# Second heads in the other half of the partitions, a swapped copy of v, and one buffer for the second pair's v

**Trace summary.** The page is one execution under the profiler, slowest core; times in us unless marked ns, Lnnn a source line. Parts: engine busy times, 40 slices in busy tenths (PEclk is TensorE's granted clock), DMA queues, the critical chain, the costliest instruction groups (busy, mean ns, idle before and its releaser), DMA issues.

```text
span 578.9 us, 20916 instructions
## 1 busy us (share of the span) xinstructions
PE 504.2 (87%) x9002; PEld 447.5 (77%) x9002; DVE 334.4 (58%) x583; ACT 283.0 (49%) x593; POOL 12.2 (2%) x19
## 2 busy tenths in 40 slices
PE   1778998788897968878869878999999999999996
PEld 1567877676786867767733428999999999999996
DVE  5686477777766767773544127655555555555552
ACT  1553354526354534513431237666656566666653
POOL 8000000000000000000000000000000000000000
PEclk9995589979759897965999997999999999999999
DMA  6884554646353261184079953010101010101001
GB/s 113 147 208 82 153 105 141 120 112 150 62 99 72 56 117 24 25 316 134 15 250 400 371 179 110 0 42 2 41 1 42 1 41 0 41 1 41 24 19 41
DMA packets 119796, 56.37 MB, mean 97 GB/s; under 512 B 102944, under 2 KB 116256, under 8 KB 119328
## 3 DMA queue, kind: packets, MB, share of 16 engines
q1 hardware_dynamic: 116512, 42.54, 29.3%
q10 hardware_dynamic: 3200, 12.58, 6.0%
HBM read 50.38 MB, written 4.72 MB: 95 GB/s over the span
## 4 chain that ended last, share of the span: by engine, by line
PE 53%; DVE 3%; issue 2%; ACT 1%; ACTq 0%; DVEq 0%
PE bank L691 12%; PE bank L693 12%; PE bank L692 12%; PE bank L681 4%; PE bank L630 2%; PE bank L607 2%; PE ybank L473 2%; PE lbank L456 2%; PE bank L543 1%; PE ybank L489 1%; PE bank L589 1%; PE bank L567 1%; PE tbank L412 1%; DVE rk L988 1%; PE bank L663 0%
## 5 line engine op out<-in xcount | busy, mean ns | idle before, releaser
L691 PE MATMUL bank<-wo_high,h_high 128*128 128x384 f32 x384 | 129.5, 337 | 1.7 <-DVE h_low L1153 1.5
L693 PE MATMUL bank<-wo_high,h_low 128*128 128x384 f32 x384 | 128.9, 336 | 0.0
L692 PE MATMUL bank<-wo_low,h_high 128*128 128x384 f32 x384 | 128.9, 336 | 0.0
L456 PE MATMUL lbank<-rk 64*64 64x32 f32 (+1 forms) x3840 | 86.4, 237 | 23.0 <-issue 17.4
L456 PEld LDWEIGHTS lbank<-rk 64*64 64x64 f32 (+1 forms) x3840 | 76.6, 154 | 36.5 <-issue 30.4
L1151 DVE CAST h_high<-h_sq 128x384 fp32r<-128x384 f32 x128 | 46.0, 359 | 96.5 <-PE bank L693 87.7
L900 ACT ACTIVATE h_relu<-bank 128x384 f32<-128x384 f32 x128 | 62.9, 492 | 74.2 <-PE bank L681 73.8
L1009 DVE COPY_PREDICATED aa<-masks,lbank 128x384 f32<-128x384 int32 (+1 forms) x80 | 59.2, 747 | 66.9 <-PE lbank L456 66.5
L988 DVE TENSOR_TENSOR rk<-rk,wl 112x768 f32<-112x768 f32 x80 | 75.9, 955 | 2.4 <-PE lbank L456 2.4
L691 PEld LDWEIGHTS bank<-wo_high,h_high 128*128 128x128 f32 x384 | 72.6, 189 | 3.1 <-issue 2.6
L1153 DVE TENSOR_TENSOR h_low<-h_sq,h_high 128x384 fp32r<-128x384 f32 x128 | 71.5, 559 | 4.5
(11 more groups left out here) (119 smaller groups left out, 457.8 us busy)
## 6 DMA issues: line engine op xcount, KB each, us to landing
w_sb<-in_moe_w_dram ACTq DMA_DIRECT2D x8, 1536.0 KB, 7.7
w_hi<-in_moe_w_dram SPq DMA_DIRECT2D x16, 384.0 KB, 9.0
nat<-in_w_dram SPq DMA_DIRECT2D x64, 72.0 KB, 2.5
nat<-in_r_dram SPq DMA_DIRECT2D x64, 72.0 KB, 2.4
nat<-in_k_dram SPq DMA_DIRECT2D x64, 72.0 KB, 2.4
v_tok<-in_v_dram SPq DMA_DIRECT2D x32, 144.0 KB, 3.0
w_lo<-in_moe_w_dram SPq DMA_DIRECT2D x1, 4608.0 KB, 16.4
out_dram<-o_sb SPq DMA_DIRECT2D x8, 576.0 KB, 3.0
```

Of the source, the lines that this page charges most:

```text
L456: last = nc.tensor.matmul(dst, src[a:b, 1, t0:t0 + rows], mov, start=True, stop=True)
L691: nc.tensor.matmul(acc, hi, wo_high[:, fb, :], start=(fb == 0), stop=False)
L692: nc.tensor.matmul(acc, hi, wo_low[:, fb, :], start=False, stop=False)
L693: last = nc.tensor.matmul(acc, lo, wo_high[:, fb, :], start=False, stop=(fb == NF - 1))
```

**Old kernel.**

- time, median of 3 runs (lowest to highest): 579.86 us (577.55 to 594.32)
- the profiled execution's own time: 580.72 us
- its span: 578.9 us
- TensorE matmul busy: 504.2 us (87%)
- VectorE busy: 334.4 us (58%)
- ScalarE busy: 283.0 us (49%)
- mean granted TensorE clock: 0.905
- near products, L473: 31.4 us busy, 768 instructions
- level products, L456: 86.4 us busy for 3840 instructions
- 16-engine share of the queue of small loads: 29.3%, 116512 packets

**Task.**

```python
for t in range(S):                       # S = 768
    kt, vt, rt, wt = (k[:, :, t], v[:, :, t], r[:, :, t], w[:, :, t])
    cur = np.einsum('bhd,bhe->bhde', u[None] * kt, vt)
    y[:, :, t] = np.einsum('bhd,bhde->bhe', rt, state + cur)
    state = wt[:, :, :, None] * state + np.einsum('bhd,bhe->bhde', kt, vt)
```

**Change tried.** The level products of each pair's second head are written to the other half of the partitions: chunk parity `par` of head `h` goes to half `par ^ h`. `y_near` therefore reads `aa` and v from that half. For the second head this needs v with its two halves exchanged, so `load_v` adds two transfers from DRAM into a new tile `v_swap` (64 partitions each), after the second head's own. The second pair's `v_tok` had two buffers, one a round ahead; it now has one, and its load for round rd is issued after the far products of round rd-1, behind the `nat` transfers of round rd+2. `k_times_v` goes on reading `v_tok`.

```diff
-        v_tok = [[sb(f"v_tok{s}{b}", [P, PER, 2, D], c=att) for b in range(1 + s)] for s in range(2)]
+        v_tok = [sb(f"v_tok{s}", [P, PER, 2, D], c=att) for s in range(2)]
+        v_swap = [sb(f"v_swap{s}", [P, PER, D], c=att) for s in range(2)]
...
             def load_v(rd, s, h):
-                sp.dma_start(v_tok[s][rd % (1 + s)][:, :, h, :], v_v[rd * 4 + 2 * s + h]).then_inc(v_loaded[s], 16)
+                src = v_v[rd * 4 + 2 * s + h]
+                sp.dma_start(v_tok[s][:, :, h, :], src).then_inc(v_loaded[s], 16)
+                if h:
+                    for half in range(2):
+                        sp.dma_start(v_swap[s][C * half:C * half + C], src[C - C * half:P - C * half])\
+                            .then_inc(v_loaded[s], 16)
...
             for s in range(2):
                 whole_nat(1, s)
-            for h in range(2):
-                load_v(1, 1, h)
             for rd in range(ROUNDS):
                 if rd > 0:
                     sp.wait_ge(y_mm[0], rd)
@@ -318,10 +322,10 @@
                         load_v(rd, 0, h)
                 for s in range(2):
                     whole_nat(rd + 2, s)
-                if rd > 0 and rd < ROUNDS - 1:
+                if rd > 0:
                     sp.wait_ge(y_mm[1], rd)
                     for h in range(2):
-                        load_v(rd + 1, 1, h)
+                        load_v(rd, 1, h)
...
             def k_times_v(rd, s):
                 pe.wait_ge(t_evac, t_out[t_use["k", rd, s, 1]])
-                pe.wait_ge(v_loaded[s], 32 * (rd + 1))
+                pe.wait_ge(v_loaded[s], 64 * (rd + 1))
...
-                        dst = lbank[s][C * par:C * par + rows, at:at + width]
+                        side = C * (par ^ h)
+                        dst = lbank[s][side:side + rows, at:at + width]
...
                         for par in range(2):
                             rows = slice(C * par, C * par + C)
+                            held = slice(C * (par ^ h), C * (par ^ h) + C)
                             at = 512 * h + i * D
-                            last = nc.tensor.matmul(ybank[rows, at:at + D], aa[rd % 2][s][rows, PER * h + i, :],
-                                                    v_tok[s][rd % (1 + s)][rows, i, h, :], start=(i == 0), stop=False,
-                                                    skip_group_check=True)
+                            mov = v_swap[s][held, i, :] if h else v_tok[s][held, i, h, :]
+                            last = nc.tensor.matmul(ybank[rows, at:at + D], aa[rd % 2][s][held, PER * h + i, :],
+                                                    mov, start=(i == 0), stop=False, skip_group_check=True)
```

More of the change, by code:

```diff
@@ L429, in k_times_v @@
                         last = nc.tensor.matmul(ybank[a:b, 512 * par + i * D:512 * par + (i + 1) * D],
-                                                k_tok[s][rows, i, a:b], v_tok[s][rd % (1 + s)][rows, i, h, :], start=True, stop=True)
+                                                k_tok[s][rows, i, a:b], v_tok[s][rows, i, h, :], start=True, stop=True)
                 last.then_inc(kv_mm[s], 1)
```

**Outcome.** The kernel now needs 2.4% more time.

The changed kernel took 594.31 us (median; 593.54 to 596.32), against 579.66 us for the kernel before in the same comparison: 1.0235 times as long, 95% interval 1.0187 to 1.0283. By the two medians alone it is 14.65 us. Some executions of every kernel fall into a slower state (the kernel before took 573.1 to 593.0 us over 19 runs beside the first four experiments), so what follows goes by ratios that leave those executions out, with their 95% intervals.

What follows compares the result with a forecast made beforehand. The prediction took TensorE, in program order, to set the pace in the attention. From 579.9 us it subtracted 8 for faster near products and added 11 for waits on the second pair's v: 583 us, between 571 and 597.

Steps and rivals of the forecast that it cites:

- the class of over 2% slower: Outcome class for the whole kernel: time more than 2% above the kernel before, chance 0.23.
- The wait for v: Second pair's k times v: v loaded behind nat transfers, new wait 3.0 us in one round, 2.2 each over five, 11 us.
- the sum: Whole kernel: 579.9 us, less 8 us of near-product gain, plus 11 us of waiting for v, giving 583 us.
- The way to 597 us: Strongest way to over 2% slower: v lands after 6 to 9 us, idle time lowers TensorE's clock, five rounds lose 5 us each.
- The last two rounds load early: Second pair's v in the last two rounds: loaded early, so only five rounds were charged 2.2 us each.
- The gain of the near products: Near products on four tiles: 1.60 to 1.0 us a group, 16 groups save about 9.6 us, counted as 8.
- gaps without a releaser: TensorE idle after fast stretches with nothing to wait for: loses part of the 9.6 us gain, leaving 8 us.
- If the wait falls where TensorE would have been starved anyway, it is free: Rival case: the new wait for v falls where TensorE lacks instructions anyway and costs nothing; time about 572 us.
- The copies: SyncE's queue: two more issues for the first pair's copies add 0.97 us ahead of the second pair's v load.

Runs made afterwards that it cites:

- the first four experiments: Kernel before with only moved halves (1.0024) or only the late buffer (1.0163); changed kernel without copies (1.0138) or with second pair's v issued sooner (1.0070).

**Why the prediction was right on the side and low on the size.**

The main cause of the loss is that the second pair's v, with one buffer, is loaded at the end of a queue of other loads and reaches TensorE too late. With nothing changed but that load moved ahead of half of the others, the changed kernel fell from 1.0235 to 1.0070 times the time before; with nothing but the late single buffer added to the kernel before, the time rose to 1.0163 (1.0047 to 1.0278). The two ways round give the same size, 1.6%. The forecast of 583 us had this cost nearly right and took 8 us of gain from it that did not come; 594.31 us lay inside the range of 571 to 597, but in the class of over 2% slower, which had been given a chance of 0.23.

**The wait for v: right in place and cause, the waits themselves half as long as forecast.** The prediction took the load's turn in SyncE's queue, added four issues and a landing, and came to a wait of 3.0 us in the round it looked at, 2.2 on average over five. Measured: 0.98, 2.30, 2.37, 0.24 us and none in those five, 2.37 us in that same round. From the first pair's far products at 65.10 us to those at 204.62 us, four rounds took 139.5 us; with the load moved ahead they took 128.7 (64.35 to 193.09) and before 128.1 (66.02 to 194.15). That is 10.8 us for four rounds, in one execution of each kernel, against the 11 us that were forecast for five, though the waits in them are only 5.9 us. So the sum's closeness is in part luck: the waits were half of what it had. The remainder is the work behind the waits: in the profiled execution TensorE ran at the lower clock for 142 us of the attention, and for 92 us with the load moved. How much of the time is due to that clock can't be said from these runs: other executions of the changed kernel had a mean clock of 0.884 to 0.896 where the profiled one had 0.870, and took the same 593.5 to 596.3 us, and at the lower clock part of the instruction gaps close, 38.4 us instead of 46.4.

**The way to 597 us, v landing 6 to 9 us late and the clock dragged down: right in the time, mostly not in the mechanism.** The landings hardly moved (median 3.1 us), and no wait for v in the five rounds was over 2.4 us. The lower clock behind the waits was there in the profiled execution, at a price that is open.

**"The last two rounds load early": wrong.** The load of the last round can't be issued before the second pair's far products of the round before, and beside the expert weights it took about 7 us to land and came late there too: 2.3 us of waiting in the changed kernel, 3.3 with the load moved, where the kernel before waited 0.9 us, for ScalarE.

**The gain of the near products, 8 us: wrong, none shows.** That four tiles of the array instead of two shorten a group was right, even too careful (1.0 us forecast, 0.92 measured, from 1.60). The Trainium skill, "TensorEngine Tiling (Array Packing)", section Key Properties, says that different tiles can load weights and multiply in parallel; the trace agrees, by those 1.60 and 0.92 us. But with the halves moved alone the kernel took 1.0024 times the time before (0.9984 to 1.0064). The failed step is that gaps without a releaser were counted as a small loss, 1.6 of 9.6 us. They go with the supply of instructions: these gaps stand at every 256th of TensorE's records and end some 1.4 us after a 16 KB transfer of the instruction queue has ended. In the attention the time at these places grew from 34.3 to 51.2 us, +16.9, as the rest shrank by 14.8, in one execution of each. From TensorE's entry into the block of 256 in front to its going on behind the transfer it takes 3.9 us, by the medians of its three parts; at their rates 256 records of the old near products take 4.3 us, which hides that, and 256 of the new ones 2.5 us. The transfers were not themselves changed by any run; with most other loads left out, the gaps stayed (34.3 us).

**"If the wait falls where TensorE would have been starved anyway, it is free": only in part.** The times at the boundaries did shrink under the waits, from 34.3 to 30.2 us with the late buffer alone, but the kernel was 1.6% slower.

**The copies.** The sum had them only as 0.97 us of issue in front of the late load; it was 2.2 us in the round shown (138.02 to 140.25). With the load moved ahead and the copies kept, 1.0070 is left against 1.0024 for the moved halves without them. The two intervals overlap, and the wait in the last round, 2.3 us longer than before, is enough for the 2.7 us between them; a cost of the copies by themselves is not shown. In the late place the kernel took 1.0138 (1.0006 to 1.0271) times the time before without the copies and 1.0235 with them, so there they may cost up to 1%, and these intervals overlap too.

The sum with the measured terms: a gain of 0 instead of 8 us, about 9.5 us instead of 11 for the late place of the load (1.65% of 578), and some 4 us (0.7%) where nothing was forecast, of which the longer wait in the last round may be 2.3. These terms are shares of the same ratio and add up to its 13.6 us by how they are made; the independent figure is the 1.63% that the late buffer cost when it was added alone.

**What to carry to other kernels.**

Before an instruction group is made faster, look at the idle time of its engine that has no releaser, and whether it recurs at fixed numbers of instructions: then the engine may be at the pace of its instruction supply, and shorter instructions may bring nothing, as here (1.0024); fewer of them would be the thing to try, which was not tried here. When a buffer is taken away, follow the load through the queue that issues it, with every issue ahead of it; where it comes late, moving its issue may recover most of the loss for no memory at all, as it did here (1.0235 to 1.0070).

**What the runs showed of the hardware that was not expected.**

A 16 KB instruction transfer is moved in about 1.0 us, but TensorE goes on only 1.2 to 1.6 us after its end, in all eight kernels, and the transfer begins a median of 1.2 to 1.7 us after TensorE has entered the block in front. Over its 55 block boundaries a stretch of 14,200 records takes 4.6 us per block in the kernel before (255.4 us), and dropping most loads from the queues left the stretch there (256.6 us).

In the traces of the kernel before, of the changed kernel, of the moved halves alone and of the load moved ahead, the granted clock fell from the 2.4 to the 1.2 GHz level 32 times between 50 and 290 us of the span, behind waits for v and behind instruction gaps alike. Each fall came during an idle gap of 0.9 to 4.4 us or within 2 us of its end. In the changed kernel one such stretch, behind a gap of 1.6 us, lasted 34 us.
